# Two tail tiles filled side by side, and the second layer's first step put next to the first layer's last product

**Trace summary.** How to read it: one execution, slowest core, us unless ns; L and a number is a source line. 1 busy time by engine, 2 the same in 40 slices (tenths; PEclk the granted TensorE clock), 3 DMA queues, 4 the chain that set the end, 5 groups by cost and what they waited for, 6 DMA issues and landing times.

```text
span 1204.4 us, 21473 instructions
## 1 busy us (share of the span) xinstructions
PE 1144.6 (95%) x7448; PEld 914.5 (76%) x7448; DVE 847.1 (70%) x1831; ACT 696.4 (58%) x1627; POOL 496.1 (41%) x806
## 2 busy tenths in 40 slices
PE   3667899999999999999999999999999999999997
PEld 2444777777777777777777788878888888888886
DVE  7999999999999999999999963445422222222221
ACT  3887778788778787777877773434322222222221
POOL 1676555565555555555555550012222222222221
PEclk9766999999999999999999999999999999999999
DMA  5430111201012110020100002530020020010000
GB/s 167 130 119 23 44 34 44 62 15 32 17 34 70 39 32 15 15 59 22 30 21 15 23 1 88 175 122 1 1 70 1 1 70 1 1 53 1 1 35 18
DMA packets 50714, 51.19 MB, mean 42 GB/s; under 512 B 5040, under 2 KB 37808, under 8 KB 50608
## 3 DMA queue, kind: packets, MB, share of 16 engines
q1 hardware_dynamic: 50608, 49.83, 13.7%
HBM read 40.37 MB, written 9.44 MB: 41 GB/s over the span
## 4 chain that ended last, share of the span: by engine, by line
PE 87%; DVE 9%; issue 1%; ACT 1%; DMA 1%; POOL 0%; SPq 0%; POOLq 0%; DVEq 0%; ACTq 0%
PE ps L489 19%; PE ps L506 17%; PE ps L553 16%; PE ps L536 16%; PE ps L468 7%; PE ps L442 6%; PE ps L453 4%; DVE work L773 4%; DVE best L764 4%; PE ps L454 1%; PE ps L520 1%; PE ps L439 1%; DMA ffn_rows<-y_rows 0%; POOL elu_lo L922 0%; ACT yT_hi L590 0%
## 5 line engine op out<-in xcount | busy, mean ns | idle before, releaser
L764 DVE MAX8 best<-work 128x8 f32<-128x576 f32 x432 | 315.9, 765 | 0.1
L922 POOL TENSOR_TENSOR elu_lo<-elu_h,elu_hi 128x512 fp32r<-128x512 f32 x72 | 93.1, 1293 | 379.0 <-ACT elu_hi L590 379.0
L773 DVE MATCH_REPLACE8 work<-best,work 128x576 f32<-128x576 f32 x288 | 219.5, 762 | 0.0
L837 DVE TENSOR_SCALAR exp_h<-exp_h 128x512 f32<-128x512 f32 x72 | 30.8, 427 | 256.2 <-ACT exp_h L717 256.2
L489 PE MATMUL ps<-xT_hi,w_in_hi 128*128 128x256 f32 x576 | 175.7, 305 | 2.2 <-POOL xT_lo L863 2.2
L489 PE MATMUL ps<-xT_lo,w_in_hi 128*128 128x256 f32 x576 | 163.4, 284 | 0.0
L489 PE MATMUL ps<-xT_hi,w_in_lo 128*128 128x256 f32 x576 | 163.0, 283 | 0.0
L717 ACT ACTIVATE exp_h<-ps 128x512 f32<-128x512 f32 x72 | 43.0, 598 | 202.9 <-PE ps L536 202.9
L489 PEld LDWEIGHTS ps<-xT_hi,w_in_hi 128*128 128x128 f32 x576 | 109.6, 190 | 50.0 <-issue 46.6
L881 POOL TENSOR_SCALAR scores<-scores,bias_and_sums 128x576 f32<-128x576 f32 x144 | 107.7, 748 | 59.5 <-DVE bias_and_sums L780 56.7
L600 ACT ACTIVATE scores<-ps 128x576 f32<-128x576 f32 x144 | 93.4, 648 | 62.9 <-PE ps L442 56.0
(11 more groups left out here) (67 smaller groups left out, 2601.8 us busy)
## 6 DMA issues: line engine op xcount, KB each, us to landing
qT_twice<-qT SPq DMA_DIRECT2D x128, 64.0 KB, 2.2
w_in_raw<-w_in SPq DMA_DIRECT2D x8, 1024.0 KB, 5.2
w_out_raw<-w_out SPq DMA_DIRECT2D x8, 1024.0 KB, 5.5
kT_halves<-kT SPq DMA_DIRECT2D x64, 72.0 KB, 2.3
ffn_rows<-y_rows SPq DMA_DIRECT2D x18, 256.0 KB, 2.9
v_rows<-v SPq DMA_DIRECT2D x16, 256.0 KB, 2.8
rows<-ffn_rows SPq DMA_DIRECT2D x4, 1024.0 KB, 6.2
out<-out_rows SPq DMA_DIRECT2D x16, 256.0 KB, 2.5
```

Of the source, the lines that this page charges most:

```text
L764: nc.vector.max(best[:, u.t % 3, 1 + n * EIGHT:1 + (n + 1) * EIGHT], src).then_inc(done, 1)
L773: nc.vector.match_replace(wk[:, u.t % 2, :], best[:, u.t % 3, 1 + n * EIGHT:1 + (n + 1) * EIGHT], src, LOWEST).then_inc(chain if n < 2 els ...
```

**Old kernel.**

| | us |
|---|---|
| median of 3 runs | 1205.89 |
| lowest and highest | 1204.3, 1206.2 |
| the profiled execution | 1206.25 |
| its span | 1204.4 |
| busy PE, DVE, ACT, POOL | 1144.6, 847.1, 696.4, 496.1 |

**Reference program.**

```python
def _attn_ref(q, k, v):                  # (4, 8, 576, 64) each
    scores = scale * np.matmul(q, k.transpose(0, 1, 3, 2))
    kth = np.partition(scores, -top_k, axis=-1)[..., -top_k:-top_k + 1]     # top_k = 32
    scores = np.where(scores >= kth, scores, -1000000000.0)
    attn = np.exp(scores - np.max(scores, axis=-1, keepdims=True))
    attn = attn / (np.sum(attn, axis=-1, keepdims=True) + 1e-09)
    return np.matmul(attn, v)
...
x = attn_out.transpose(0, 2, 1, 3).reshape(2304, 512)
h = x @ w1_in;  x = (h - np.tanh(h)) @ w1_out
h = x @ w2_in;  out = np.where(h > 0, h, np.exp(np.minimum(h, 0)) - 1) @ w2_out
```

**Modification.**

`plan` puts the units in another order. Batch 0 now does its four tiles without its tails. Tails of batch 0 and heads of batch 1's first tile alternate, and tails of batch 1 follow; the eight tails of batches 2 and 3 stand together ahead of batch 3's heads. By the slot rule above, which is unchanged, the h steps then stand in slots 20 to 163 and the y steps in 21 to 164, and every group begins 5 slots after its last unit. Loads of k and v follow the last unit that uses what they replace. The loop of slots now ends with the last y step, and PE does h2(0,0) ahead of that y step. ACT's `copy_y` of the last group stands behind the first `elu_hi`. `elu_hi` and `elu_lo` have a place of their own behind `out_rows`, and the wait for the save is gone; SP loads the last part of w2_out ahead of that save. Rows of batch 0 are turned one slot later, counted from the last group's first slot, which is now 148, and ACT and DVE split them a slot after PE's transposes, as w2's first parts are.

```diff
 def plan(batches, per, heads):
     units = []
+    def tails(b, *pairs):
+        for p in pairs:
+            units.append(Unit(len(units), b, None, pair=p))
+    def two_heads(b, r, p):
+        for h in (2 * p, 2 * p + 1):
+            units.append(Unit(len(units), b, b * per + r, head=h, pair=p))
     for b in range(batches):
-        for r in range(per):
-            for h in range(heads):
-                units.append(Unit(len(units), b, b * per + r, head=h, pair=h // 2))
-            if r == 0:
-                for p in range(heads // 2):
-                    units.append(Unit(len(units), b, None, pair=p))
+        first_row = 0
+        if b == 1:
+            tails(0, 0, 1)
+            two_heads(1, 0, 0)
+            tails(0, 2)
+            two_heads(1, 0, 1)
+            tails(0, 3)
+            two_heads(1, 0, 2)
+            tails(1, 0)
+            two_heads(1, 0, 3)
+            tails(1, 1, 2, 3)
+            first_row = 1
+        elif b == 3:
+            tails(2, 0, 1, 2, 3)
+            tails(3, 0, 1, 2, 3)
+        for r in range(first_row, per):
+            for p in range(heads // 2):
+                two_heads(b, r, p)
...
-    LAST = y_slot[-1] + 1
+    LAST = y_slot[-1]
...
+    last_use = {}
+    for u in units:
+        for h in (2 * u.pair, 2 * u.pair + 1) if u.tail else (u.head,):
+            last_use[u.batch, h] = u.t
...
-        first = 24 if b == 1 else last_unit_of[(b - 1) * PER - 1] + 4
+        first = 16 if b == 1 else last_use[b - 2, H - 1] + 1
...
-        first = last_unit_of[b * PER - 1] - (H - 1)
         for j in range(PAIRS):
-            v_load_slot[first + 2 * j + 6] = (b, j)
+            v_load_slot[last_use[b - 1, 2 * j + 1] + 4] = (b, j)
...
-        g2_hi = place("elu_hi", [P, 2, BANK], F32R)
-        g2_lo = place("elu_lo", [P, 2, BANK], F32R)
+        at[0] += KC * RING * P * 4
         e2 = place("exp_h", [P, 2, BANK])
         g2 = place("elu_h", [P, 2, BANK])
...
         res = place("out_rows", [P, CPB, DM])
+        g2_hi = place("elu_hi", [P, 2, BANK], F32R)
+        g2_lo = place("elu_lo", [P, 2, BANK], F32R)
...
-        w2_in_at = {6: (0, 1), 7: (2, 3)}
-        w2_out_at = {8: (0, 1), 9: (2, 3)}
+        w2_in_at = {7: (0, 1), 8: (2, 3)}
+        w2_out_at = {9: (0, 1), 10: (2, 3)}
...
-        ROWS_AT = {2: 0, 3: 1, 4: 2, 5: 3}
+        ROWS_AT = {3: 0, 4: 1, 5: 2, 6: 3}
...
                 if b > 0:
-                    sp.wait_ge(attended, event_of[last_unit_of[b * PER - 1] - (H - 1) + 2 * j + 1] + 1)
+                    sp.wait_ge(attended, event_of[last_use[b - 1, 2 * j + 1]] + 1)
...
+            load_w2_out(FB - 1)
+            for j in range(GN):
+                save_y(GROUPS - 1, j)
             for n in range(RING):
                 sp.wait_ge(y_saved[n], (TILES - n + RING - 1) // RING * DMA)
...
                 if g == 0 and f < 2:
-                    pe.wait_ge(g_done_late, CHUNKS - EARLY)
+                    pe.wait_ge(g_done_late, CHUNKS - EARLY - 1 + f)
...
                 if exped_u:
                     turn_weights(exped_u)
+                if s == LAST:
+                    h2(0, CPB, 0)
                 if s in y_in:
                     y_step(y_in[s])
...
-            h2(0, CPB, 0)
             h2(0, CPB, 1)
...
-                if at_last(s) in ROWS_AT:
-                    rows_high(0, ROWS_AT[at_last(s)])
+                if at_last(s - 1) in ROWS_AT:
+                    rows_high(0, ROWS_AT[at_last(s - 1)])
...
+                    high(g2_hi[:, f % 2, :], g2[:, f % 2, :]).then_inc(g2_high, 1)
                     if g == 0 and f == 0:
-                        for n in range(RING):
-                            sc_e.wait_ge(y_saved[n], (TILES - n + RING - 1) // RING * DMA)
-                    high(g2_hi[:, f % 2, :], g2[:, f % 2, :]).then_inc(g2_high, 1)
+                        for j in range(GN):
+                            copy_y(GROUPS - 1, j)
...
-                if at_last(s) in ROWS_AT:
-                    rows_low(0, ROWS_AT[at_last(s)])
+                if at_last(s - 1) in ROWS_AT:
+                    rows_low(0, ROWS_AT[at_last(s - 1)])
```

More of the change, by code:

```diff
@@ L319, in load_k @@
                 if b > 1:
-                    sp.wait_ge(scored, last_unit_of[(b - 1) * PER - 1] - (H - 1) + h + 1)
+                    sp.wait_ge(scored, last_use[b - 2, h] + 1)
                 for half in (0, 1):
```

**Outcome.** Faster: a run takes 1.1% less time than it did.

The changed kernel takes **1191.24 us** (median of 4 runs, 1191.2 to 1192.23); the kernel before, run beside it, 1205.1 (1203.67 to 1206.2). The ratio is 0.9888, 95% interval 0.9871 to 0.9905: faster by 1.1%, or 13.9 us. The forecast was 1187.5 us, a gain of 18.4, so it lies inside the range and 3.7 us above the forecast. The profiled execution took 1191.2 us, its span is 1189.4 (before 1204.4), 15.0 less. The medians show less than that, 13.9, because the profiled execution of the kernel before, 1206.25, lay above its median, and that of the changed kernel did not. For the same reason 0.4 of the 3.7 us are no error of the sum: the forecast took its median 0.36 us under the profiled execution.

A forecast was written before the change was run, and what follows sets the result against it. DVE paces attention with PE nearly as full; the end is when PE becomes full plus its work and stalls. 11.3 + 0.4 - 0.2 + 2.3 - 0.25 + 4.9 - 0.1 = 18.35 us, giving 1187.5 us, range 1184.5 to 1192.5.

The forecast's parts named there:

- Four slots earlier: Four h and y steps move from behind attention into slots 20 to 23, each saving 2.82 us: 11.3 us gained.
- How late PE starts: At the first h step, now in slot 20, PE is less late: +0.4 us, between +0.9 and -1.7.
- tails: In attention, 16 tails instead of 12 meet h steps, in slots of 4.98 instead of 4.88 us: -0.2 us.
- Rows: Where batch 0's rows are turned and split for the second layer, PE's stall for gT_lo goes: 2.3 us gained.
- w_in_hi: Where the last yT_hi shares its slot with two w_in_hi, gT_lo comes late for PE: -0.25 us.
- The seam: Between the two layers, the waits for gT_lo and the save go and the clock stays up: 4.9 us gained.
- exp of h2(0,1): At the second layer's start, this exp stands behind y_rows and two w_in_hi, delaying PE at h2(0,2): -0.1 us.
- rival A: Half clock lasts through slots 20 and 21, so PE starts late: +0.4 becomes -3.2, 1191.1 us; chance 0.09.
- It now lies elsewhere.: At the seam, elu_hi no longer lies over y_rows, so its wait for their save goes; part of the 4.9 us.
- B: At the seam, elu_lo or w_in_lo comes late and a gap stays: 4.9 becomes 2.45, 1190.0 us; chance 0.08.
- C: At five group starts in full slots, PE waits for late xT_lo and never recovers: slower, 1212.5 us; chance 0.02.
- D: Steps put into slots 20 to 23 make DVE wait as long as they save: 1198.8 us; chance 0.02.

The follow-up runs named there:

- p_all: The changed kernel with every tile placed at a multiple of 64 bytes instead of 32: 1182.89 us, ratio 0.9816.
- p_yt: The changed kernel with yT, rows and out_rows 32 bytes further on, elu_hi and elu_lo another 32 bytes beyond that: 1187.52 us, ratio 0.9852.

**Why the prediction was right, and where it was wrong.**

- **Four slots earlier, 11.3 us:** right. Attention's slots are as long (DVE's first MAX8 of a unit, slot by slot), and the old order of units costs 11.8 us.
- **How late PE starts, +0.4, and tails, -0.2:** the first h step at a clock of 1.00, a floor by xT_lo, DVE untouched by eight tails in a row. The h step of slot 143 starts at 704.61 against 705.22, with DVE 0.05 earlier: +0.6 for both terms, where +0.2 was taken: 0.4 too low, within the bounds given.
- **Rows, +2.3, and w_in_hi, -0.25:** the stall went and the late gT_lo is at the place named. Seven slots around the turning and splitting last 22.15 us instead of 23.84 (the transposes included), so both terms came to 1.7, not 2.05. The collision was mis-sized: the two slots around it last 2.89 and 3.50 us, 0.75 more than two of 2.82. The working counted ACT's two `w_in_hi` only; DVE's two `w_in_lo`, 0.68 us in the chain above, stand ahead of gT_lo as well.
- **The seam, 4.9, and exp of h2(0,1), -0.1:** 18.34 - 13.57 = 4.8 us. No wait, no 0.50. The margin of 0.15 held: elu_lo ended at 778.45 (777.15 and 1.30 us in POOL's timeline), and y2 started at 778.61.
- **Luck in the sum.** That the second y2 comes 18.34 us earlier by 18.35 forecast is in part luck: the start and the tails gave 0.4 more than their terms, the rows 0.35 less.
- **The clock:** rival A didn't come in the profiled execution of the changed kernel, but its price, 3.6 us, showed in that of `p_all`, whose other runs were shorter. The Trainium skill (TensorE: Matmul & The Clock Gate, Part 1) says that the number of slow products differs between runs of one kernel. The times of `p_all` agree with that, 1181.98 to 1185.38 us; but only one execution of each kernel has a trace, so the start itself was not seen twice.
- **The step that failed: "It now lies elsewhere."** Moving elu was costed as the end of a wait, and "the rest of the second layer as it was". An address was taken to cost nothing, without a row for it. It cost 3.25 us: twelve y2 matmuls take 2.80 us instead of 2.75. The prediction named "changes by over 0.5 us" there as what would prove it wrong, and in this step it was. That the time still lies inside the range is luck: the upper end, 1192.5, was set for rivals A and B, neither of which came, and 1191.24 is next to A's 1191.1 by chance. The row that could have warned was in the trace of before: h2 and y2 are both twelve matmuls of 512 columns, and took 2.80 and 2.75.
- **Rivals:** B (no gap stayed), C and D (the old order of units costs 11.8 us) fell. Against C: PE's matmuls wait for xT_lo once, 1.42 us ahead of the very first h step. Of the later groups only weight loads wait for it, four times and 1.5 us together, beside matmuls that go on.

The sum and the result then agree: 18.35 - 3.25 = 15.1 us, against 15.0 by the spans.

**What to carry to other kernels.**

When two groups of equal matmuls take different times at the same clock, ask why before changing anything: here a gap of 2% pointed to 9.4 us that 32 bytes of padding gave, and 96 bytes did not. Moving a tile is a change of its own, so compare the time of one step of each product before and after, not only the waits. And where work is moved next to other work, count the partners on both engines (`w_in_hi` has a `w_in_lo`), for the chain goes through the later one.

**What the runs showed of the hardware.**

The pace of float32r matmuls of 512 columns, 128 by 128, depended in the second layer on where in SBUF their two operands lie: 227 ns where the tiles are a multiple of 512 bytes apart, 230 to 234 on average with rests of 32, 64 or 128 bytes. Each product depended on its own tiles: in `p_yt` h2 takes 2.73 us and y2 2.79. The full pace was not there at once: behind a slow h2, the first five matmuls of y2 took 230 ns each in the kernel before, and the six of the first layer's last y step took 230 in the changed kernel, with tiles 161 x 512 bytes from the weights. Matmuls of 256 columns did not gain (24 in 2.87 us against 2.84). What in the chip does this no run shows.
